# Retention, routing and two expert layers on one core: the state product in quarters of TensorE's array, one transfer per tile, and a new order of slabs and gather

### What does this kernel compute?

```python
for t in range(S):                      # q, k, v: [2, 8, 768, 64]
    state = gamma * state + outer(k[t], v[t])
    y[t] = q[t] @ state / sqrt(D)
x = y as [1536, 512]
logits = x @ w_gate                     # 8 experts
e = argmax(logits); gate = softmax(logits)[e]
x = gate * (relu(x @ w1[e]) @ w2[e])    # 512 -> 1024 -> 512, up to `capacity` tokens an expert
out = square(relu(x @ w_in)) @ w_out    # 512 -> 2048 -> 512
```

### What was edited?

- The state is kept without the zeros, 64 columns a pair of heads. `from_state` makes eight products of 64 x 64, each on one quarter of TensorE's array; y lies in two banks of PSUM, and for odd pairs of heads its halves are swapped. The rank and count products move to other places in PSUM. The decay constants, the gate weights and the copy of the rows follow that order: the gate weights load in three transfers, the rows are copied by three instructions, the state by one.
- Tiles from the third on load in one transfer of 8 KB pieces, issued when the tile's buffer is free; a batch's last tile, which needs no K rows, in two.
- Slab 2 is issued one tile before the end instead of after the last rows are written; slab 3 after the gather has landed.
- Ten products that nobody reads stand between the first tile's scores and its chunk product.

```diff
...
     t = np.arange(P)
-    head = 2 * np.arange(NP)[None, :] + (np.arange(P) // D)[:, None]
-    g = gamma[head]
+    pairs, halves = np.arange(NP)[None, :], (np.arange(P) // D)[:, None]
+    g = gamma[2 * pairs + halves]
+    g_y = gamma[2 * pairs + (halves + pairs) % 2]
     def put(name, a):
...
-    put("odec", g[:, :, None] ** t[None, None, :] / np.sqrt(D))
+    put("odec", g_y[:, :, None] ** t[None, None, :] / np.sqrt(D))
     put("krdec", gamma[None, None, :] ** -(P * np.arange(C)[None, :, None] + t[:, None, None]).astype(float))
...
         ps_scores = ps[:, 0:2, :].rearrange("p b (r t) -> p b r t", r=NP)
-        ps_y = ps[:, 2, :].rearrange("p (r n) -> p r n", r=NP)
+        ps_y = ps[:, 2:4, 0:2 * P].rearrange("p i (r n) -> p i r n", r=2)
         ps_state = ps[:, 4, 0:NP * D].rearrange("p (r n) -> p r n", r=NP)
...
         ps_logits = ps[:, 6, P:P + E]
-        ps_rank = ps[:, 3, 0:E]
-        ps_count = ps[:, 3, E:2 * E]
+        ps_rank = ps[:, 6, P + E:P + 2 * E]
+        ps_count = ps[:, 3, 2 * P:2 * P + E]
         ps_first = ps[:, 7, 0:4].rearrange("p (r a) -> p r a", r=2)
...
         q_dec = [out_rows[:, i, :].rearrange("p (r t) -> p r t", r=NP) for i in range(2)]
-        state = sb("state", [P, NP, P], F32)
+        state = sb("state", [P, NP, D], F32)
         xT = sb("xT", [P, NP, P], F32)
...
         def _(sp):
             def load_kq(t):
-                sp.dma_start(kq_in[t % 3], tiles_in[t * P:(t + 1) * P, 0:2 * BANK]).then_inc(kq_landed[t % 3], 16)
-            def load_kv(t):
-                a = BANK if chunk(t) == C - 1 else 0
-                sp.dma_start(y_sorted[:, 4 * BANK * (t % 3) + 2 * BANK + a:4 * BANK * (t % 3 + 1)],
-                             tiles_in[t * P:(t + 1) * P, 2 * BANK + a:4 * BANK]).then_inc(kv_landed[t % 3], 16)
+                sp.dma_start(kq_in[t % 3], tiles_in[t * P:(t + 1) * P, 0:2 * BANK]).then_inc(tile_landed[t % 3], 16)
+            def load_tile(t):
+                if chunk(t) < C - 1:
+                    sp.dma_start(y_sorted[:, 4 * BANK * (t % 3):4 * BANK * (t % 3 + 1)],
+                                 tiles_in[t * P:(t + 1) * P, :]).then_inc(tile_landed[t % 3], 16)
+                else:
+                    load_kq(t)
+                    sp.dma_start(v_rows[t % 3], tiles_in[t * P:(t + 1) * P, 3 * BANK:4 * BANK]
+                                 ).then_inc(last_v_landed, 16)
             def send_rows(t):
...
+            def load_slab(j):
+                sp.dma_start(stage[:, j, :], slabs[j * P:(j + 1) * P, :]).then_inc(slab_landed[j], 16)
...
             sp.dma_start(cst[:, 0:first], consts[:, 0:first]).then_inc(causal_landed, 16)
-            sp.dma_start(v_rows[0], tiles_in[0:P, 3 * BANK:4 * BANK]).then_inc(kv_landed[0], 16)
+            sp.dma_start(v_rows[0], tiles_in[0:P, 3 * BANK:4 * BANK]).then_inc(v_landed[0], 16)
             sp.dma_start(k_rows[0], tiles_in[0:P, 2 * BANK:3 * BANK]).then_inc(first_k_landed, 16)
...
             sp.dma_start(cst[:, first:], consts[:, first:]).then_inc(const_landed, 16)
-            sp.dma_start(wg[:, :, :].rearrange("p k e -> p (k e)"), w_gate).then_inc(const_landed, 16)
+            gate = w_gate.rearrange("p (a i e) -> p a i e", i=2, e=COLS)
+            wg_pairs = wg[:, :, :].rearrange("p (a i) e -> p a i e", i=2)
+            sp.dma_start(wg_pairs[:, :, 0, :], gate[:, :, 0, :]).then_inc(const_landed, 16)
+            for lo in (0, D):
+                sp.dma_start(wg_pairs[lo:lo + D, :, 1, :], gate[D - lo:2 * D - lo, :, 1, :]).then_inc(const_landed, 16)
             sp.dma_start(cap_i[:, :], capacity).then_inc(const_landed, 16)
-            load_kv(1)
-            load_kq(2)
-            load_kv(2)
+            sp.dma_start(kv_in[1], tiles_in[P:2 * P, 2 * BANK:4 * BANK]).then_inc(v_landed[1], 16)
+            load_tile(2)
             sp.wait_ge(const_ready, 1)
...
             for t in range(NT):
-                if t + 3 < NT:
-                    sp.wait_ge(scores_ready, t + 1)
-                    load_kq(t + 3)
                 if t:
                     send_rows(t - 1)
+                if t == NT - 2:
+                    load_slab(2)
                 if t + 3 < NT:
...
                         sp.wait_ge(y_ready, t + 1)
-                    load_kv(t + 3)
+                    load_tile(t + 3)
             send_rows(NT - 1)
-            sp.wait_ge(row_sent[(NT - 1) % 4], 16 * NT // 4)
-            for j in (2, 3):
-                sp.dma_start(stage[:, j, :], slabs[j * P:(j + 1) * P, :]).then_inc(slab_landed[j], 16)
+            for r in range(2):
+                sp.wait_ge(slots_landed[r], 16)
+            load_slab(3)
             sp.wait_ge(token_sent, 16 * NT)
...
             def scale_v(t):
-                pool.wait_ge(*landed(kv_landed, t))
+                if t < 2:
+                    pool.wait_ge(v_landed[t], 16)
+                elif chunk(t) == C - 1:
+                    pool.wait_ge(last_v_landed, 16 * (t // C + 1))
+                else:
+                    pool.wait_ge(*landed(tile_landed, t))
                 if t >= 2:
...
             def scale_q(t):
-                act.wait_ge(*landed(kq_landed, t))
+                act.wait_ge(*landed(tile_landed, t))
                 act.wait_ge(causal_landed, 16)
             def copy_state(t):
...
                 act.wait_ge(state_ready, with_state(t))
-                act.wait_ge(state_zero, 1)
-                for lo in (0, D):
-                    nc.scalar.activation(state[lo:lo + D, :, lo:lo + D], ps_state[lo:lo + D, :, :], ACT.Copy
-                                         ).then_inc(state_copied, 1)
+                nc.scalar.activation(state[:, :, :], ps_state, ACT.Copy).then_inc(state_copied, 1)
...
                 act.wait_ge(rows_ready, t + 1)
-                nc.scalar.activation(x_rows[:, i, :], ps_rows, ACT.Copy).then_inc(rows_copied, 1)
+                to = x_rows[:, i, :].rearrange("p (a i h d) -> p a i h d", i=2, h=2, d=D)
+                rows_ = ps_rows.rearrange("p (a i h d) -> p a i h d", i=2, h=2, d=D)
+                nc.scalar.activation(to[:, :, 0], rows_[:, :, 0], ACT.Copy)
+                nc.scalar.activation(to[:, :, 1, 0], rows_[:, :, 1, 1], ACT.Copy)
+                nc.scalar.activation(to[:, :, 1, 1], rows_[:, :, 1, 0], ACT.Copy).then_inc(rows_copied, 1)
...
             def keep_y(t):
                 dve.wait_ge(y_ready, t + 1)
-                nc.vector.tensor_tensor(xT[:, :, :], ps_y, odec, ALU.mult).then_inc(xT_ready, 1)
+                nc.vector.tensor_tensor(xT[:, :, :].rearrange("p (a i) n -> p i a n", i=2), ps_y,
+                                        odec.rearrange("p (a i) n -> p i a n", i=2), ALU.mult).then_inc(xT_ready, 1)
...
                 if t == 0:
-                    dve.wait_ge(const_landed, 48)
+                    dve.wait_ge(const_landed, 80)
                     nc.vector.tensor_copy(cap_f[:, :], cap_i[:, :])
...
                 else:
-                    pe.wait_ge(*landed(kq_landed, t))
+                    pe.wait_ge(*landed(tile_landed, t))
                 q = q_dec[t % 2] if chunk(t) else q_in[t % 3]
...
+            def y_part(r, hp):
+                at = (hp + r) % 2 * D
+                return ps_y[at:at + D, r % 2, r // 2, :]
             def from_state(t):
-                pe.wait_ge(state_copied, 2 * with_state(t))
-                for r in range(NP):
-                    nc.tensor.matmul(ps_y[:, r, :], state[:, r, :], q_dec[t % 2][:, r, :],
-                                     start=r == 0, stop=False, skip_group_check=True)
+                pe.wait_ge(state_copied, with_state(t))
+                for r, hp, lo, hi in heads():
+                    nc.tensor.matmul(y_part(r, hp), state[lo:hi, r, :], q_dec[t % 2][lo:hi, r, :],
+                                     start=r < 2, stop=False, skip_group_check=True)
...
                         pe.wait_ge(masked, 2 * t + r // 2 + 1)
-                    done = nc.tensor.matmul(ps_y[lo:hi, r, :], v_dec[t % 2][:, r * P + lo:r * P + hi],
-                                            attn[:, hp, r, :], start=chunk(t) == 0 and r == 0, stop=r == NP - 1,
+                    done = nc.tensor.matmul(y_part(r, hp), v_dec[t % 2][:, r * P + lo:r * P + hi],
+                                            attn[:, hp, r, :], start=chunk(t) == 0 and r < 2, stop=r >= 2,
                                             skip_group_check=True)
...
             def route(t):
-                pe.wait_ge(const_landed, 48)
+                pe.wait_ge(const_landed, 80)
                 pe.wait_ge(xT_ready, t + 1)
+                if t:
+                    pe.wait_ge(rank_step, t)
                 for r in range(NP):
...
             pe.wait_ge(ones_ready, 1)
-            for _ in range(32):
-                nc.tensor.matmul(ps[:, 4, 0:P], ones[:, :], ones[:, :], start=True, stop=True)
+            def unread(n):
+                for _ in range(n):
```

(13 more changed lines are left out.)

### What did one profiled run look like?

How to read it: one execution, slowest core, us unless ns; L and a number is a source line. 1 busy time by engine, 2 the same in 40 slices (tenths; PEclk the granted TensorE clock), 3 DMA queues, 4 the chain that set the end, 5 groups by cost and what they waited for, 6 DMA issues and landing times.

```text
span 522.1 us, 8938 instructions
## 1 busy us (share of the span) xinstructions
PE 499.2 (96%) x3149; PEld 436.3 (84%) x3149; DVE 281.1 (54%) x519; ACT 267.1 (51%) x426; POOL 134.7 (26%) x123
## 2 busy tenths in 40 slices
PE   6999976999999999999999999999999999999993
PEld 5888855999999999999788888888888888888882
DVE  3677873887788688778562333444333236332111
ACT  3546662857757767677553444354443337433210
POOL 1433520010010110680142221352212235122212
PEclk9999997999999999999999999999999999999998
DMA  8999535576575674785652222225223223100002
GB/s 279 288 302 343 147 128 192 213 283 231 200 281 182 260 278 160 224 241 167 221 215 97 91 82 80 106 74 222 80 80 136 87 99 111 50 0 0 0 0 80
DMA packets 20709, 82.36 MB, mean 158 GB/s; under 512 B 6609, under 2 KB 6865, under 8 KB 13521
## 3 DMA queue, kind: packets, MB, share of 16 engines
q1 hardware_dynamic: 17392, 72.63, 40.5%
q0 software_dynamic: 3008, 7.36, 3.7%
q10 hardware_dynamic: 288, 2.10, 1.1%
HBM read 75.72 MB, written 6.36 MB: 157 GB/s over the span
## 4 chain that ended last, share of the span: by engine, by line
PE 87%; DMA 4%; issue 3%; DVE 2%; ACT 1%; POOL 1%; SPq 1%; DVEq 0%; POOLq 0%; ACTq 0%
PE ps L315 49%; PE ps L335 18%; PE ps L337 9%; PE ps L1002 2%; PE ps L993 2%; PE ps L1101 2%; PE ps L985 1%; DMA slot_rows<-x_all,row_block 1%; DMA cap_i<-capacity 1%; PE ps L1029 1%; DMA x_all<-x_rows 1%; PE ps L1012 1%; PE ps L1023 1%; ACT w_hi L539 1%; POOL out L496 1%
## 5 line engine op out<-in xcount | busy, mean ns | idle before, releaser
L315 PE MATMUL ps<-w_hi,h_split 128*128 128x512 f32 x384 | 125.1, 389 | 0.0
L707 DVE TENSOR_TENSOR w_lo<-stage,w_hi 128x2048 fp32r<-128x2048 f32 x46 | 104.6, 2289 | 33.2 <-ACT w_hi L539 33.2
L315 PE MATMUL ps<-x_split,w_hi 128*128 128x512 f32 x384 | 118.3, 389 | 0.7 <-DVE x_split L928 0.7
L491 POOL TENSOR_TENSOR square<-relu 128x512 f32<-128x512 f32 x48 | 64.1, 1336 | 190.4 <-ACT relu L674 190.0
L539 ACT ACTIVATE w_hi<-stage 128x2048 fp32r<-128x2048 f32 x54 | 102.2, 1907 | 11.8 <-PE ps L315 11.8
L942 DVE TENSOR_TENSOR h_split<-square,h_split 128x512 fp32r<-128x512 f32 x48 | 33.2, 693 | 134.7 <-POOL square L491 134.7
L674 ACT ACTIVATE relu<-ps 128x512 f32<-128x512 f32 x48 | 28.6, 597 | 130.3 <-PE ps L315 130.3
L315 PEld LDWEIGHTS ps<-x_split,w_hi 128*128 128x128 f32 x384 | 72.0, 188 | 15.8 <-DVE x_split L928 1.0
L315 PEld LDWEIGHTS ps<-w_hi,h_split 128*128 128x128 f32 x384 | 72.0, 188 | 14.9
L335 PE MATMUL ps<-h_split,w_hi 128*128 128x440 f32 x256 | 80.3, 373 | 0.5 <-DVE w_lo L707 0.5
L335 PE MATMUL ps<-x_split,w_hi 128*128 128x440 f32 x256 | 79.9, 373 | 0.5 <-DVE x_split L834 0.4
(11 more groups left out here) (130 smaller groups left out, 520.2 us busy)
## 6 DMA issues: line engine op xcount, KB each, us to landing
stage<-slabs SPq DMA_DIRECT2D x54, 1024.0 KB, 4.9
y_sorted<-tiles_in SPq DMA_DIRECT2D x21, 512.0 KB, 8.8
x_all<-x_rows SPq DMA_DIRECT2D x12, 256.0 KB, 7.5
stage<-slabs ACTq DMA_DIRECT2D x2, 1024.0 KB, 11.5
y_sorted<-tiles_in SPq DMA_DIRECT2D x4, 256.0 KB, 6.0
cst<-consts SPq DMA_DIRECT2D x1, 549.0 KB, 6.5
slot_rows<-x_all,row_block POOLq DMA_INDIRECT x16, 5.2
row_next<-slot_token SPq DMA_DIRECT2D x14, 0.5 KB, 2.5
```

Of the source, the lines that this page charges most:

```text
L315: done = nc.tensor.matmul(out_ap, w[a], x[b], start=first and n == 0, stop=last and n == 2)
L491: nc.gpsimd.tensor_tensor(square[:, f % 2, :], relu[:, f % 2, :], relu[:, f % 2, :], ALU.mult).then_inc(f_square, 1)
L707: nc.vector.tensor_tensor(w_lo[:, j, :], stage[:, j, :], w_hi[:, j, :].bitcast(F32), ALU.subtract).then_inc(split_done, 1)
```

### How long did it take before?

| | before |
|---|---|
| time, median of 3 runs | 526.67 us (526.17 to 527.32) |
| the profiled execution's own time | 523.89 us |
| its span | 522.1 us |
| TensorE busy | 499.2 us (96% of the span) |
| VectorE, ScalarE, GpSimd busy | 281.1, 267.1, 134.7 us |
| moved by DMA | 82.36 MB, mean 158 GB/s |

### Did it help?

The edit hardly moved the run time (+0.41%).

| | before | after |
|---|---|---|
| time, median of 20 runs | 527.21 us (524.24 to 530.48) | 528.86 us (526.45 to 532.64) |
| ratio after/before | | 1.0041, 95% interval 1.0024 to 1.0059 |
| the profiled execution's own time | 523.89 us | 528.72 us |
| its span | 522.1 us | 526.9 us |

The changed kernel is slower by 0.4%. The profiled execution of before was one of its faster ones (523.89 against a median of 527.21 us), so the two traces lie 4.8 us apart, where the medians lie 1.7 us apart; sizes are taken from the ratios, and from the traces only where the time goes.

A forecast was written before the change was run, and what follows sets the result against it. TensorE was taken to bound the tiles (12 to 67 us) and expert blocks, with a chain of waits between; -4.4 + 1.5 + 0.7 + 0.3 - 2.5 - 1.0 = -5.4 us, from 526.7 to 521.3 us, range 516.5 to 525.5.

The forecast's parts named there:

- TensorE's products set the pace from 12 to 67 us, so 4.4 us less of them, less 1.5 us for the transfers.: Tile stage: state product falls from 0.99 to 0.55 us in ten tiles, 4.4 us less; 1.5 us given back for transfers.
- One transfer per tile makes q wait for V as well: 1.5 us.: Tile loads: transfers are nearly late, and one per tile makes q wait for V too; 1.5 us more.
- The forecast's own counter-case: Tiles turn transfer-bound, TensorE waits for q, its clock falls, eight tiles lose 1 us each: 529 us; slower at 0.09.
- The gate weights in three transfers: 0.7 us.: Start: three transfers of smaller pieces delay the constants on which the first tile waits; 0.7 us more.
- The 0.3 us for the row copies: End of the tiles: copying the rows in three instructions costs 0.3 us more.
- The gather 2.5 us shorter, and 1.0 us of clock given back.: After the tiles: gather has the DMA engines to itself, 2.5 us less; shorter wait restores transposes' clock, about 1 us less.

### Why was the prediction wrong?

**The main cause: the tile's input is issued too late.** Loading each tile in one transfer, issued when its whole buffer is free, made the kernel slower; put alone into the kernel before, it cost 1.14% (ratio 1.0114, interval 1.0075 to 1.0152), 6.0 us of the 524.27 us that before takes on that chip. Taken out of the changed kernel alone, it brought the time from 1.0041 to 0.9980 of before (0.9954 to 1.0006), which is no longer slower, and no clear gain either. Before, a tile's K and q were asked for as soon as the scores had freed their half of the buffer, 4 us ahead of the other half. After, the transfer of tile eight of twelve was issued at 32.59 us instead of 27.09 us, in the same moment as a slab of 1 MB, and landed at 44.2 us; TensorE idled for 3.63 us, and then ran at a granted clock of 0.50 for some 8 us. With both halves in transfers of their own but issued at the late moment, the kernel was as slow as changed (1.0038), so it is the moment and not the size of the transfer. With the two weight slabs of 1 MB left out of the tile stage, and the single late transfer kept, the wait before tile eight's scores was gone and the time was 0.9955 of before: the late issue stops TensorE that long only where the DMA engines have the slabs to carry as well. What leaving out the slabs is worth with the early issue was not measured.

**"TensorE's products set the pace from 12 to 67 us, so 4.4 us less of them, less 1.5 us for the transfers."** This is the step that failed, and it held the largest gain of the forecast's sum, so nothing of that size was left to set against the late issue. The product's size was nearly right: 0.99 us became 0.60 us a tile, 3.9 us in ten tiles against 4.4 us forecast. But with the quarter products alone in the kernel before, the time did not move: 0.9999 (0.9966 to 1.0031). In the trace of that kernel TensorE idled for transfers in tiles eight and nine (1.09 and 0.82 us) and before tiles ten and eleven (1.42 and 1.45 us), though K and q were issued early: those of tile eleven landed 17.68 us after their issue. Before, TensorE had been busy all the time, and the DMA engines nearly so too; the prediction saw GpSimd wait 8 us for one transfer and booked a fixed 1.5 us instead of asking how much earlier the transfers could come. Two stretches of before had warned of it, by engine, granted clock and DMA (us, then busy us of PE, PEld, DVE, ACT, POOL, then clock, DMA share and GB/s):

```profile
12.00:25.00 13.00, 13.00 (x185) 11.19 (x178) 9.00 (x36) 7.73 (x22) 6.06 (x6) 1.00 0.95 307
25.00:45.00 20.00, 19.35 (x278) 16.12 (x274) 13.83 (x56) 9.55 (x27) 6.12 (x6) 1.00 0.98 300
```

The second number from the right is the DMA share: 0.95 and 0.98, beside a TensorE that is busy for 13.00 of 13 and 19.35 of 20 us. Both were occupied nearly all the time in the same stretch, and to shorten TensorE's work there gave nothing. The share says that the DMA engines were occupied, not how many bytes they bring: in the same trace they moved 414 GB/s at a share of 1.06 from 45 to 50 us, and 241 GB/s at 1.08 from 50 to 55 us.

**"One transfer per tile makes q wait for V as well: 1.5 us."** The transfer was named, and both the reason and the size were off. The reason is the later issue, and the size is 6.0 us alone in the kernel before, or 0.6% of the changed kernel (3.2 us; 3.1 us by the two runs on one chip that differ in the moment of issue only, 526.21 against 523.08 us). The forecast's own counter-case, that the tiles turn transfer-bound, TensorE's clock falls and the time ends at 529 us, is what came: 528.86 us. That the time is so near is luck in part: it wasn't eight tiles that lost 1 us each beyond the gains, but in the trace mostly one, 3.9 us before tile eight and 2.6 us in it at the low clock.

**"The gate weights in three transfers: 0.7 us."** That the three transfers delay the start is shown by the traces: tile three's scores start at 17.3 to 18.0 us in the four kernels that have them, and at 15.6 to 16.8 us in the four that load the gate weights in one. In the time it did not show: with one transfer for the gate weights tile three's scores started 1.3 us earlier (16.06 against 17.34 us), and waits for later transfers took it back, so its worth in time isn't shown. The 0.3 us for the row copies and the ten products that nobody reads were not tested by themselves.

**"The gather 2.5 us shorter, and 1.0 us of clock given back."** From the end of the tiles to the first expert product it became 2.2 us shorter in all. From the first gather's issue to its last transposes it went from 7.4 to 5.2 us, near the forecast. But the write of the last rows, now issued behind slab 2, took 6.24 us instead of 5.61 us, and the clock of the stretch was 0.77 before and after: the transposes still ran at 1.11 us for half of them against 1.97 us for all. What the new order of the slabs gives by itself could not be told from nothing: with the quarter products and early transfers, the kernel was at 0.9986 of before with the new order (and the unread products) and at 0.9999 without, each with an interval of 0.3% to either side.

The Trainium skill, DMA: Bandwidth & Descriptors, "Rules for kernel authors", advises transfers of 1 MB and more for bandwidth, and also to issue a transfer early and wait for it late. In this kernel the two rules pull against each other, and the measurement sides with the second: 512 KB issued 5.5 us earlier beats 1 MB (0.9980 against 1.0041), and 512 KB issued late does not (1.0038). The same page says that transfers issued from several engines run on the same 16 DMA engines and interleave; the trace agrees, in that tile eight's transfer and the slab that ScalarE issued 0.01 us later needed 11.6 us to bring the tile's part; without the slabs that part, issued at 32.73 us, was there when q was scaled at 40.61 us, and the wait was gone.

The Trainium skill, TensorEngine Tiling (Array Packing), "Theoretical Speedup", gives up to twofold for a dimension of at most 64. The product of 64 x 64 quarters, which leaves out the half of the padded one that is zeros, took 0.60 us against 0.99 us here, 1.65 times as fast.

What stays open is why the time of the kernel before itself lies anywhere between 524.2 and 530.5 us, a spread larger than what the change did to it; its one trace is of an execution near the lower end. The times go with the granted clock: of 25 executions on one chip the five of 526.2 to 528.1 us had a mean granted clock of 0.978 to 0.985, the twenty others 0.984 to 0.991. Whether TensorE waits for transfers in them, as in the kernels with the quarter products, no trace shows.

### What carries over to other kernels?

Before pricing a shorter product, look at the DMA share of the same stretch: where it stands as high as TensorE's (here 0.95 and 0.98), ask how much earlier the transfers can come, for here 3.9 us less of products gave nothing. When transfers are merged, ask at what moment each part could be issued: a buffer that comes free in two halves and is asked for only when both are free loses the lead that kept the consumer fed. A transfer that something else issues in the same moment, here a slab of weights, can decide how much of the lost lead is felt.

### What did the runs show of the hardware?

What a wait costs afterwards differed: behind 3.63 us the granted clock went to 0.50 and tile eight took 8.2 us instead of 4.7 us in the changed kernel, and behind 3.64 us it took 6.5 us instead of 5.1 us with the single transfer alone. Waits of 0.9 to 1.1 us in three tiles in a row, with both transfers at the late moment, left the clock at 1.00, and yet that kernel was as slow against before as the changed one (1.0038 against 1.0041). With the quarter products alone a transfer of 512 KB, under way from 40.88 us on at a DMA share of 0.94 to 1.01, landed after 17.68 us; the slabs of 1 MB in the expert stage landed after 4.9 us (median). The last write of 256 KB took 4.7 to 5.6 us in the three kernels that issue slab 2 after it, and 5.4 to 7.3 us in the five that issue a slab of 1 MB ahead of the last two writes.
